# First pair: mask rows of head 0 turned straight into place, key rounding on ScalarE, fewer zero matmuls

**Trace summary.** The page is one execution under the profiler, slowest core; times in us unless marked ns, Lnnn a source line. Parts: engine busy times, 40 slices in busy tenths (PEclk is TensorE's granted clock), DMA queues, the critical chain, the costliest instruction groups (busy, mean ns, idle before and its releaser), DMA issues.

```text
span 776.7 us, 11783 instructions
## 1 busy us (share of the span) xinstructions
PE 740.2 (95%) x4013; PEld 629.6 (81%) x4013; DVE 420.7 (54%) x773; ACT 375.6 (48%) x716; POOL 177.0 (23%) x277
## 2 busy tenths in 40 slices
PE   7899999999999977999999999999999999999994
PEld 5788999988999855778888888788888888888883
DVE  5688798889988854665555555443222212222121
ACT  3687878887788823665566565533011110111010
POOL 5334324334565961101010101100002000010001
PEclk9899999999999997999999999999999999999997
DMA  7875374453748257665546543330001000010001
GB/s 149 208 178 122 79 165 111 106 130 95 184 102 210 86 207 167 253 252 194 187 136 232 208 158 123 122 109 1 0 1 55 0 1 1 0 55 1 0 1 54
DMA packets 61325, 86.28 MB, mean 111 GB/s; under 512 B 32576, under 2 KB 34768, under 8 KB 60752
## 3 DMA queue, kind: packets, MB, share of 16 engines
q1 hardware_dynamic: 54016, 74.80, 34.0%
q0 software_dynamic: 3376, 6.35, 2.3%
q10 hardware_dynamic: 3872, 4.36, 1.8%
HBM read 56.01 MB, written 9.05 MB: 84 GB/s over the span
## 4 chain that ended last, share of the span: by engine, by line
PE 83%; DVE 4%; POOL 3%; issue 2%; ACT 2%; another core or an unknown queue 1%; DMA 1%; ACTq 1%; SPq 0%; DVEq 0%; POOLq 0%
PE ps L1039 17%; PE ps L742 12%; PE ps L821 7%; PE ps L1054 6%; PE ps L1056 6%; PE ps L1055 6%; PE ps L955 4%; PE ps L797 4%; PE ps L793 3%; PE ps L957 3%; PE ps L956 3%; PE ps L968 3%; PE ps L970 3%; PE ps L969 3%; PE ps L808 2%
## 5 line engine op out<-in xcount | busy, mean ns | idle before, releaser
L1314 ACT ACTIVATE g<-ps 128x512 f32<-128x512 f32 x48 | 28.7, 598 | 205.4 <-PE ps L1039 205.4
L1705 DVE CAST gt_h<-g 128x512 fp32r<-128x512 f32 x48 | 20.5, 428 | 179.7 <-ACT g L1314 179.6
L1444 DVE TENSOR_TENSOR pt_l<-ps,pt_h 128x384 fp32r<-128x384 f32 x192 | 98.1, 551 | 31.9 <-ACT pt_h L1147 31.1
L1147 ACT CAST pt_h<-ps 128x384 fp32r<-128x384 f32 x192 | 84.8, 486 | 18.8 <-PE ps L742 18.5
L1400 DVE TENSOR_REDUCE nmax<-ps 128x1 f32<-128x768 f32 x96 | 91.0, 949 | 5.3 <-PE ps L797 5.3
L1123 ACT ACTIVATE probs<-ps,nmax 128x768 f32<-128x768 f32 x96 | 88.4, 920 | 5.6 <-DVE nmax L1400 5.6
L742 PE MATMUL ps<-ident,probs 128*128 128x128 f32 x576 | 84.3, 279 | 3.2 <-ACT probs L1123 1.6
L742 PEld LDWEIGHTS ps<-ident,probs 128*128 128x128 f32 x576 | 66.8, 142 | 12.5 <-DVE pt_l L1444 6.7
L1039 PE MATMUL ps<-x2t_h,wl 128*128 128x512 f32 x192 | 74.9, 390 | 1.5 <-DVE wl L1621 1.5
L1054 PE MATMUL ps<-wh,gt_l 128*128 128x512 f32 x192 | 74.8, 389 | 0.0
L1039 PE MATMUL ps<-x2t_h,wh 128*128 128x512 f32 x192 | 74.7, 389 | 0.0
(11 more groups left out here) (204 smaller groups left out, 1502.4 us busy)
## 6 DMA issues: line engine op xcount, KB each, us to landing
raw<-in_moe_w SPq DMA_DIRECT2D x32, 1024.0 KB, 7.4
ka<-hi_t SPq DMA_DIRECT2D x32, 192.0 KB
raw<-in_moe_w_in SPq DMA_DIRECT2D x4, 1024.0 KB, 5.9
raw<-in_moe_w_out SPq DMA_DIRECT2D x4, 1024.0 KB, 7.2
xg<-xs ACTq DMA_DIRECT2D x15, 256.0 KB, 3.6
qn<-in_q SPq DMA_DIRECT2D x16, 192.0 KB, 3.7
vn<-in_v SPq DMA_DIRECT2D x8, 384.0 KB, 4.2
qa<-hi_t SPq DMA_DIRECT2D x16, 192.0 KB
```

Source lines behind the costliest of these rows:

```text
L1147: nc.scalar.copy(pt_h[g % 2][:, half * GT:(half + 1) * GT, t3 * P:(t3 + 1) * P], ps[:, 4 + half, 0:GQ].rearrange("p (c n) -> p c n", c=GT) ...
L1444: nc.vector.tensor_tensor(pt_l[g % 2][at_p], ps[:, 4 + half, 0:GQ].rearrange("p (c n) -> p c n", c=GT), pt_h[g % 2][at_p].bitcast(F32), AL ...
```

**Starting point.**

- median of 3 runs: 777.92 us (777.77 to 779.69)
- profiled execution: its time, its span: 778.16 us, 776.7 us
- TensorE busy: 740.2 us (95%)
- VectorE, ScalarE, GpSimd busy: 54%, 48%, 23%
- TensorE on the chain that ended last: 83%
- mean granted clock: 0.983

**Task.**

```python
q_assign = np.argmax(np.einsum('bhsd,hcd->bhsc', q_n, c_n), axis=-1)
k_assign = np.argmax(np.einsum('bhsd,hcd->bhsc', k_n, c_n), axis=-1)
mask = q_assign[:, :, :, None] == k_assign[:, :, None, :]
scores = scale * np.matmul(q, k.transpose(0, 1, 3, 2))
scores = np.where(mask, scores, -1000000000.0)
attn = softmax(scores)            # q, k, v: (2, 8, 768, 64), 16 centroids a head
x = matmul(attn, v)               # then to (1536, 512)
x = moe(x)                        # best of 8 experts, 512 -> 1024 -> 512
out = h * sigmoid(1.702 * h) @ w_out, with h = x @ w_in
```

**Patch.** ScalarE now rounds the keys of the first pair and VectorE only the queries; VectorE subtracts for the queries, GpSimd for the keys (before, the other way round). The one-hot of head 0, queries and keys, is turned a second time, by twelve more transposes, into partitions 64 to 79 of PSUM banks 4 and 5, and ScalarE and VectorE copy it straight into `qb` and `kb`; its two DMAs are gone. The wait for the turned one-hot stands later in the DMA queue, ahead of head 1's mask rows alone. The calls of `idle` in the first pair go from 7, 1, 2, 6, 4 to 4, 1, 2, 5, 1.

```diff
--- before.py
+++ after.py
@@ -236,6 +236,9 @@
         x_ready = sem("x_ready")
         x32_done = sem("x32_done")
         h_done = sem("h_done")
+        h0_done = sem("h0_done")
+        h1_done = sem("h1_done")
+        m_ready0 = sem("m_ready0")
         l_done = sem("l_done")
         s_stack = [[sem(f"s_stack{i}{h}") for h in range(2)] for i in range(2)]
         c_wide = sem("c_wide")
@@ -447,19 +450,18 @@
                 for n, w in enumerate((w_gate, w_output_gate)):
                     sp.dma_start(fold[half * D:(half + 1) * D, :, D + n * E:D + (n + 1) * E], w.rearrange("(h d) e -> d h e", d=D)).then_inc(s_wg, 16)
             load_values(0)
-            sp.wait_ge(h_done, 2)
+            sp.wait_ge(h0_done, 2)
             query_high(0, 0)
-            sp.wait_ge(h_done, 4)
+            sp.wait_ge(h1_done, 2)
             key_high(0, 0)
             sp.wait_ge(l_done, 4)
             low_rows(0, 0)
             load_heads(sp, q_v, qn, s_q, 1)
-            sp.wait_ge(t_done, 1)
-            mask_rows(0, 0)
             load_heads(sp, k_v, kn, s_k, 1)
             query_high(0, 1)
             key_high(0, 1)
             low_rows(0, 1)
+            sp.wait_ge(t_done, 1)
             mask_rows(0, 1)
             load_values(1)
             sp.wait_ge(s_zero, 1)
@@ -603,7 +605,10 @@
 
             def low(n, j):
 
-                wait_apart(pool, h_done, 4 * n + j + 1)
+                if n == 0:
+                    wait_apart(pool, h1_done, j - 1)
+                else:
+                    wait_apart(pool, h_done, 4 * (n - 1) + j + 1)
                 cols = slice((j % 2) * GQ, (j % 2 + 1) * GQ)
                 nc.gpsimd.tensor_tensor(lo_t[j // 2][:, cols], x32[j // 2][:, cols], hi_t[j // 2][:, cols].bitcast(F32), ALU.subtract).then_inc(l_done, 1)
 
@@ -615,7 +620,7 @@
                     rev[:, :].unsqueeze(1).to_broadcast([P, 4 * T, C]), ALU.mult,
                 ).then_inc(c_val, 1)
 
-            for j in range(2):
+            for j in range(2, 4):
                 low(0, j)
             split_v(0)
 
@@ -783,6 +788,15 @@
                     last = nc.tensor.transpose(dst[:, t * P:(t + 1) * P], onehot[:, 2 * (t % GT) + t // GT, :], ident_b[:, :])
                 last.then_inc(t_ready, 1)
 
+            def first_masks():
+
+                wait_apart(pe, oh_ready, 1)
+                for a, bank in ((0, 4), (2, 5)):
+                    dst = ps[D:D + C, bank, 0:S // 2].bitcast(BF16)
+                    for t in range(T):
+                        last = nc.tensor.transpose(dst[:, t * P:(t + 1) * P], onehot[:, 2 * (t % GT) + t // GT, a * C:(a + 1) * C], ident_b[:, :])
+                    last.then_inc(m_ready0, 1)
+
             def scores(tile, s, par, stacks=None):
 
                 bank, h, t = score_bank(s), s // T, s % T
@@ -823,7 +837,7 @@
                     last.then_inc(pv_done, 1)
 
             pe.wait_ge(s_zero, 1)
-            idle(7)
+            idle(4)
             pe.wait_ge(s_ident, 2)
             pe.wait_ge(s_cstep, 7)
             tr(ps[:, 7, 0:P], cent[:, :, :].rearrange("p a d -> p (a d)")).then_inc(s_cent_t, 1)
@@ -835,9 +849,10 @@
             pe.wait_ge(s_cent_ok, 1)
             clusters(0)
             clusters_by_token(0)
-            idle(6)
+            idle(5)
+            first_masks()
             masks(0, (c_read, 1))
-            idle(4)
+            idle(1)
             scores(0, 0, 0, stacks=0)
             scores(1, 1, 0)
             transposed(1, 0, (t_done, 1))
@@ -1135,7 +1150,12 @@
             nc.scalar.activation(warm[:, 0:1], zeros[:, 0:1], ACT.Exp)
             for j in range(4):
                 out_32(0, j, True, bank=2 + j)
+            act.wait_ge(x32_done, 4)
+            for cols in (slice(0, GQ), slice(GQ, 2 * GQ)):
+                nc.scalar.copy(hi_t[1][:, cols], x32[1][:, cols]).then_inc(h1_done, 1)
             wide_out(0)
+            act.wait_ge(m_ready0, 1)
+            nc.scalar.copy(qb[0][0][D:D + C, :], ps[D:D + C, 4, 0:S // 2].bitcast(BF16)).then_inc(s_mask[0][0], 16)
             mask_out(0)
             exps(0, 0, 0)
 
@@ -1369,7 +1389,7 @@
 
                 dve.wait_ge(x32_done, 4 * n + j + 1)
                 cols = slice((j % 2) * GQ, (j % 2 + 1) * GQ)
-                nc.vector.tensor_copy(hi_t[j // 2][:, cols], x32[j // 2][:, cols]).then_inc(h_done, 1)
+                nc.vector.tensor_copy(hi_t[j // 2][:, cols], x32[j // 2][:, cols]).then_inc(h0_done, 1)
 
             def cluster_maxima(n, part):
 
@@ -1420,11 +1440,11 @@
                     rden[:, 1, gp, :].unsqueeze(2).to_broadcast([P, GT, D]), ALU.mult,
                 ).then_inc(xn_done, 1)
 
-            for j in range(4):
+            for j in range(2):
                 high(0, j)
-            dve.wait_ge(h_done, 4)
+            dve.wait_ge(h0_done, 2)
             for cols in (slice(0, GQ), slice(GQ, 2 * GQ)):
-                nc.vector.tensor_tensor(lo_t[1][:, cols], x32[1][:, cols], hi_t[1][:, cols].bitcast(F32), ALU.subtract).then_inc(l_done, 1)
+                nc.vector.tensor_tensor(lo_t[0][:, cols], x32[0][:, cols], hi_t[0][:, cols].bitcast(F32), ALU.subtract).then_inc(l_done, 1)
             cluster_maxima(0, 0)
             dve.wait_ge(c_read, 1)
             dve.wait_ge(s_const, 8)
@@ -1434,6 +1454,8 @@
             ).then_inc(c_val, 1)
             cluster_maxima(0, 1)
             pick_clusters(0)
+            dve.wait_ge(m_ready0, 2)
+            nc.vector.tensor_copy(kb[0][0][D:D + C, :], ps[D:D + C, 5, 0:S // 2].bitcast(BF16)).then_inc(s_mask[0][0], 16)
             maxima(0, 0)
             maxima(1, 1)
 
```

**Predicted.** TensorE was taken to bound the kernel almost everywhere, busy for 95% of the span. A gain of 2.9 us at the start, less 0.4, plus about 1.5 for the clock, is 4.0 us: 773.9 us, range 771.6 to 776.4.

**After the run.** Run time stayed within half a per cent, down by 0.4%.

The changed kernel takes 775.06 us (median of 5 runs, 775.01 to 776.52) against 777.92 us for the kernel before: ratio 0.996, interval 0.9943 to 0.9976. It is faster by 2.9 us.

What follows compares the result with a forecast made beforehand.

Steps and rivals of the forecast that it cites:

- The sum: Whole kernel: 2.9 us from the start, less 0.4, plus about 1.5 for the clock, a gain of 4.0 us.
- The start: First 22 us, up to head 0's masked product: it starts at 18.4 instead of 21.32 us, 2.9 us earlier.
- The one-hot: First pair: with roundings on ScalarE and key subtractions on GpSimd, it is ready about 1.2 us earlier.
- The copies: Behind the twelve added transposes: two copies side by side take 0.8 to 0.95 us, ending at 17.9 us.
- The clock: First tiles, at half clock from 23.7 to 30.1 us: 6 in 10 that it stays up, about 1.5 us.
- The cold start: First transposes and cluster products: with three of seven zeros left out they may start cold, costing 0.5 to 1 us.
- a delay taken out of the start reaches the end: Whole span: TensorE is busy for 95% of it, so time saved at the start should reach the end.

**Why the prediction was right, and which of its steps missed.**

The time was forecast as 773.9 us (771.6 to 776.4), faster; 775.06 us was measured. Direction and range held. The sum had a gain of 4.0 us; the median gained 2.86 us and the profiled execution 1.64 us. In that profile the start and the clock together brought 5.1 us, more than the sum had, and 3.4 us of it were lost again by pair 2, for which the sum had no term. That the time still fell into the range is in part luck, as these two misses have opposite signs.

**Main cause of the gain: the direct copies of head 0's mask rows.** They replace two issues and a transfer by transposes and two copies side by side. From the one-hot to the first masked product it took 4.26 us before and 2.25 us after. The fewer zero matmuls belong to that: with the direct copies and the old zeros it took 3.54 us, and with the fewer zeros but the mask by DMA 4.28 us. With the direct copies alone undone the kernel took 778.44 us, no faster than before (ratio 0.9993, 0.9971 to 1.0016). With them kept, the ratio was 0.9964 with the old rounding and 0.996 with the old zeros, against 0.996 for the whole change. The new rounding alone, with the mask by DMA and the old zeros, gave 0.9991 (0.9977 to 1.0005). Part of the loss in the kernel without the direct copies may come from the fewer zeros that it kept, as its wait for the transfer was 2.71 us instead of 1.39. The direct copies alone, with the old rounding and the old zeros, were not run.

**The start: right.** It was to be 2.9 us shorter; the masked product started 2.81 us earlier (18.51 instead of 21.32). The one-hot came 0.8 us earlier, not 1.2. Its last step took 0.88 us instead of 0.21, as it ran beside a subtraction of GpSimd and ended at 16.26, just behind it (13.63 plus 2.56 is 16.19). The copies took 0.79 and 0.95, as forecast.

**The clock: right in kind, a little larger.** The kernel before ran its first tiles at half clock from 23.4 to 30.2 us (the prediction read 23.7 to 30.1). The changed kernel does not, and its lead grows from 2.81 to 5.08 us by the cluster products of pair 1. These are 2.3 us, where the sum had 1.5; its own figures, 2 us at 6 in 10, give 1.2. Of the four profiled kernels with the direct copies, three kept the full clock from 16 to 31 us; of the four without them, none did. What keeps it up is not shown: two executions with the same instructions up to there lost the clock at 17.2 and at 23.4 us. The Trainium skill, page "TensorE: Matmul & The Clock Gate", Part 1, says of the warm-up at a kernel's start that the slow clock is the default which activity releases, and that the point of the change differs between runs of one kernel. These two executions agree: the zero matmuls at their start stood 0.43 us apart until 6.24 us in one and until 6.66 us in the other, and closer from then on.

**The cold start: not in this profile, but seen in others.** 0.4 us were taken off for leaving out three of the first zeros. The profiled execution paid nothing (cluster products at 10.27, before 10.23). The kernel before had its first zeros 0.43 us apart, at half clock, until 6.24 us, where the prediction read 5.8. But in two of four profiled kernels with four zeros at the start the first transposes ran slowly, 1.4 to 1.5 us for six instead of 0.8 to 0.9; in none of four with seven zeros. Only one of the two was cold from the start: with the mask by DMA the last two zero matmuls before them still took 1.06 us, and the cluster products started at 11.91. With the old rounding those two took 0.60 us, so the clock had risen; it fell at 8.7 us, after a wait of 1.71 us for the queries, and the cluster products started at 12.43. How often the changed kernel itself pays either was not measured.

**The step that failed: that a delay taken out of the start reaches the end.** Of 5.08 us at pair 1, 1.67 us were left at pair 2. The sum had no term for the stacks of pair 1, which come by a chain of their own: landing of pair 0's rows, GpSimd, and twelve copies with the mask rows behind them in one queue. Its mask rows came 2.6 us earlier, TensorE 5.1 us, and the slack there was about 1 us. So TensorE waited 1.57 us at 46.5 us and then ran at half clock from 49.9 to 53.3 us, which is the bulk of the other 1.8 us. The loss went with the wait in the other profiles too. With the old zero matmuls the start was 1.9 us later, the wait 0.7 instead of 1.6 us, and 0.98 us of the lead was lost instead of 3.4, so the lead at pair 2 was larger by 0.5 us. With the old rounding that product came 0.3 us late behind the one before it, and 0.40 us was lost. With those mask rows moved ahead in the queue there was no wait, and a lead of 3.61 us at pair 1 was still 3.61 at pair 2; but such a lead would hardly have met the rows late without the move either.

**What stays open.** The move of the mask rows was expected to give 772.8 us and gave 775.06 us, the median of the change. Its one profile lost the clock in the first tiles instead. Whether the clock falls somewhere in nearly every execution, and so caps what the removed wait can bring, one profile of each kernel can't tell. The four executions of the changed kernel that were not profiled ended 0.8 to 1.5 us before the profiled one, and whether they had the wait and the half clock behind it is not known. With the old zero matmuls the median was 776.09 us (ratio 0.996, 0.9939 to 0.9982), and that can't tell whether their 1.3 us reach the end or not.

**What to carry to other kernels.**

When a start is made faster, follow the next supply that doesn't start with it: here the next pair's copies had 1 us of slack, and a lead of 5.1 us ran into it. Small strips that the next product waits for are better put in place by engines that stand idle than sent through a queue full of large copies. Zero matmuls that stand under a wait cost nothing until the wait is removed: here they were worth 1.3 of 2.0 us once it was. Count them again then, and watch the ones that warm the clock.

**What was not expected of the hardware.**

- A wait of 1.57 us on TensorE at 46.5 us was followed by half clock from 49.9 to 53.3 us, and two products took 0.99 instead of 0.59 us. Waits of 0.7 us and less at the same place, in the changed kernel with the old zeros and with the old rounding, were followed by full clock. But the length of the wait does not decide it alone: ahead of the one-hot's transposes TensorE waited 1.99 us in the changed kernel and kept the full clock, and 2.00 us, after the same instructions, in the one with pair 1's mask rows moved, where it fell at 17.4 us.
- One and the same stretch of instructions ended with the clock at half from 17.2 us in one execution and from 23.4 us in another. A cold start shows in durations only: two zero matmuls took 1.06 us and six transposes 1.54 us while the column of the granted clock read 1.00. Where the clock had risen and fell again at 8.7 us, the column read 0.50.
- A small VectorE operation (192 bf16 a partition) took 0.88 us beside a GpSimd subtraction and 0.21 us without one, ending as GpSimd ended. The Trainium skill, page "SBUF — State Buffer", section "SBUF: two separate sides", says that the port pair shared by the two is an exclusive lock for the whole instruction, not a split bandwidth. This trace agrees for this operation: it ended 0.07 us after the subtraction. A float32 reduction beside the same subtraction took its usual 0.55 us, at 14.11, so not every VectorE operation is held.
- Moving the key rounding to ScalarE sped up what stayed on VectorE: two roundings take 0.74 us and two subtractions 1.03 us, where beside GpSimd two roundings took 2.14 and two subtractions 1.51.
